# Slot inputs behind the last network, rows and logits in one product, the last gather ahead of a scatter, eight of twelve output banks on VectorE

### What is the reference?

```python
# 1: attention with product features, 4 heads of 32, gives x [4352, 128]
x = num / den
# 2: experts with a capacity of 544 = 4352 / 8 tokens each
logits = x @ w_gate
for idx in np.argsort(-logits.flatten()):     # best pair of token and expert first
    if token is free and the expert has room: assign
for e in range(8):
    y[mask_e] = np.maximum(x[mask_e] @ w1[e], 0) @ w2[e]
# 3: soft experts with 32 slots (4 for each of 8 experts)
l2 = y @ phi                                   # [4352, 32]
d = softmax over tokens of l2
slot_input = d.T @ y                           # [32, 128]
slot_out = two-layer network of each expert on its 4 slots
out = softmax over slots of l2 @ slot_out      # [4352, 128]
```

### What was edited?

Four parts, independent of each other.

1. `ident` and `phi` lie side by side in one tile, `ident_phi`. `outputs` issues one product of 160 columns per block, with `yT`'s block as weights: columns 0 to 127 are the rows, 128 to 159 the logits. Three blocks go to bank 4 and two to bank 5, and `out_rows_ready` rises after each of the banks. `keep_outputs` copies the logits by bank, in nine instructions instead of six.
2. `slot_inputs(0, ...)` is taken out of the last network and issued in four pieces behind it, around `outputs(7)`, `turn_maxima(1, 3)` and `spread_maxima(1, 6)`, in place of twelve `keep_warm` products, of which two stay.
3. POOL issues gather(7) before scatter(5) instead of after it.
4. ScalarE keeps output banks 1, 3, 5 and 11 (one, one, four and two tiles); VectorE takes the other eight.

```diff
@@ -50,7 +50,8 @@
 HI = 2 * BLOCKS
 DIG, BASE = 64, 80
 METS, LISTED = 2 * TILES + 12, 2 * TILES + 24
-L2_COL = P
+OUT_WIDTH = P + SLOTS
+IN_FIRST = 3
 TO_FLOOR = [0.5 ** (s + 1) - 0.5 for s in SHIFTS]
 KAPPA = [(-TO_FLOOR[1], 0.0), (TO_FLOOR[1], 0.0), (0.5 ** (DIGITS[3] + 1), -(0.5 ** (DIGITS[3] + SHIFTS[3] + 1))),
          (TO_FLOOR[3] - TO_FLOOR[4] * 0.5 ** DIGITS[4], 0.0), (TO_FLOOR[4], 0.0), (0.0, 0.0)]
...
@@ -90,7 +91,8 @@
         l2_dram = nc.dram_tensor("slot_logits_by_token", [N, SLOTS], F32, kind="Internal").ap()
 
 
-        ident = sb("ident", [P, P], F32)
+        ident_phi = sb("ident_phi", [P, P + SLOTS], F32)
+        ident, phi_sb = ident_phi[:, 0:P], ident_phi[:, P:P + SLOTS]
         ones_f = sb("ones_f", [P, P], F32)
         ones_b = sb("ones_b", [P, P], BF16)
         warm = sb("warm", [P, 512], BF16)
...
@@ -260,6 +261,8 @@
         OUT_BANKS = [(w, q, list(range(PER_QUAD * q + a, min(PER_QUAD * q + z, TILES))))
                      for w, (a, z) in enumerate(((0, 1), (1, 5), (5, PER_QUAD))) for q in range(4)]
         OUT_BANKS = [bank for bank in OUT_BANKS if bank[2]]
+        BY_SCALAR = [n for n, (w, q, _) in enumerate(OUT_BANKS) if (w, q) in ((0, 1), (0, 3), (1, 1), (2, 3))]
+        BY_VECTOR = [n for n in range(len(OUT_BANKS)) if n not in BY_SCALAR]
         REUSED = {n: [m for m, (w1, q1, _) in enumerate(OUT_BANKS[:n]) if (w1 % 2, q1) == (w % 2, q)]
                   for n, (w, q, _) in enumerate(OUT_BANKS)}
 
...
@@ -390,8 +393,8 @@
                 gather(i - 1, 1)
                 scatter(i - 2, 0)
             gather(PHASES - 1, 2)
+            gather(PHASES, 3)
             scatter(PHASES - 2, 1)
-            gather(PHASES, 3)
             scatter(PHASES - 1, 2)
             scatter(PHASES, 3)
 
...
@@ -546,15 +549,12 @@
             def outputs(k):
 
                 pe.wait_ge(S["y_copied"], k + 1)
-                pe.transpose(psum[0:TAIL, 5, 0:P], yT[:, CAP - TAIL:CAP], ident[:])
                 for b, rows in enumerate(rows_of):
-                    mm = pe.matmul(psum[0:rows, 5, L2_COL + b * SLOTS:L2_COL + (b + 1) * SLOTS],
-                                   yT[:, b * P:b * P + rows], phi_sb[:], start=True, stop=True)
-                mm.then_inc(S["l2_ready"], 1)
-                for b, rows in enumerate(rows_of[:-1]):
-                    bank, at_col = 4, b * P
-                    mm = pe.transpose(psum[0:rows, bank, at_col:at_col + P], yT[:, b * P:b * P + rows], ident[:])
-                mm.then_inc(S["yt_ready"], 1)
+                    bank, at_col = (4, b * OUT_WIDTH) if b < IN_FIRST else (5, (b - IN_FIRST) * OUT_WIDTH)
+                    mm = pe.matmul(psum[0:rows, bank, at_col:at_col + OUT_WIDTH], yT[:, b * P:b * P + rows],
+                                   ident_phi[:], start=True, stop=True)
+                    if b in (IN_FIRST - 1, BLOCKS - 1):
+                        mm.then_inc(S["out_rows_ready"], 1)
 
             def turn_rows(k):
 
...
@@ -689,14 +689,16 @@
                 pe.matmul(psum[:, bank, 0:SLOTS], ones_f[0:SLOTS, :], cdiag[:], start=True, stop=True)\
                     .then_inc(S["cm_spread"], 1)
 
-            def slot_inputs(n, bank, first, end):
-
-                pe.wait_ge(S["exp_ready"], n + 1)
-                for t in range(first, end):
+            def slot_inputs(n, bank, first, end, a, z):
+
+                if a == first:
+                    pe.wait_ge(S["exp_ready"], n + 1)
+                for t in range(a, z):
                     rows, q = rows_of[t % BLOCKS], t % 4
                     mm = pe.matmul(psum[32 * q:32 * q + SLOTS, bank, 0:YW], l2s[0:rows, t, :], ytok[0:rows, t, :],
                                    start=t < first + 4, stop=t >= end - 4)
-                mm.then_inc(S["si_summed"], 1)
+                if z == end:
+                    mm.then_inc(S["si_summed"], 1)
 
             turn_rows(PHASES - 1)
             outputs(PHASES - 2)
...
@@ -708,18 +710,18 @@
             turn_maxima(0, 0)
             products(PHASES, 10, 14)
             spread_maxima(0, 1)
-            products(PHASES, 14, 26)
+            products(PHASES, 14, len(PRODUCTS))
             pe.wait_ge(S["yt_copied"], PHASES + 1)
-            slot_inputs(0, 0, 0, EARLY)
-            products(PHASES, 26, len(PRODUCTS))
+            slot_inputs(0, 0, 0, EARLY, 0, 8)
             outputs(PHASES)
-            keep_warm(2, 3)
+            slot_inputs(0, 0, 0, EARLY, 8, 20)
             turn_maxima(1, 3)
-            keep_warm(2, 3)
+            slot_inputs(0, 0, 0, EARLY, 20, 27)
             spread_maxima(1, 6)
-            keep_warm(2, 6)
+            slot_inputs(0, 0, 0, EARLY, 27, EARLY)
+            keep_warm(2, 2)
             pe.wait_ge(S["yt_copied"], EXPERTS + 1)
-            slot_inputs(1, 7, EARLY, TURN_TILES)
+            slot_inputs(1, 7, EARLY, TURN_TILES, EARLY, TURN_TILES)
             keep_warm(2, 3)
 
             pe.wait_ge(S["part_ready"], 1)
...
@@ -773,7 +775,10 @@
             for n in range(0, len(OUT_BANKS), 2):
                 pair = OUT_BANKS[n:n + 2]
                 for m in [m for j in range(len(pair)) for m in REUSED[n + j]]:
-                    pe.wait_ge(S[("out_copied_v", "out_copied_a")[m % 2]], m // 2 + 1)
+                    if m in BY_SCALAR:
+                        pe.wait_ge(S["out_copied_a"], BY_SCALAR.index(m) + 1)
+                    else:
+                        pe.wait_ge(S["out_copied_v"], BY_VECTOR.index(m) + 1)
                 most = max(len(tiles) for _, _, tiles in pair)
                 for step_no in range(most):
                     for w, q, tiles in pair:
...
@@ -844,30 +849,38 @@
                 t0 = BLOCKS * k
                 return t[:, t0 + first:t0 + first + count] if isinstance(k, int) else t[:, bass.ds(t0 + first, count)]
 
-            def stay_on_chip(k):
-                full = BLOCKS - 1
-                act.copy(at_turn(k, l2s, 0, full),
-                         psum[:, 5, L2_COL:L2_COL + full * SLOTS].rearrange("p (b s) -> p b s", s=SLOTS))
-                act.copy(at_turn(k, l2s, full, 1)[0:TAIL, 0, :],
-                         psum[0:TAIL, 5, L2_COL + full * SLOTS:L2_COL + BLOCKS * SLOTS]).then_inc(S["l2_kept"], 1)
+            first_blocks = psum[:, 4, 0:IN_FIRST * OUT_WIDTH].rearrange("p (b c) -> p b c", c=OUT_WIDTH)
+            later_blocks = psum[:, 5, 0:(BLOCKS - IN_FIRST) * OUT_WIDTH].rearrange("p (b c) -> p b c", c=OUT_WIDTH)
+
+            def first_logits(t):
+                return act.copy(t, first_blocks[:, :, P:OUT_WIDTH])
+
+            def later_logits(t):
+                full = BLOCKS - IN_FIRST - 1
+                act.copy(t[:, 0:full], later_blocks[:, 0:full, P:OUT_WIDTH])
+                return act.copy(t[0:TAIL, full], later_blocks[0:TAIL, full, P:OUT_WIDTH])
 
             def keep_outputs(k):
 
-                full = BLOCKS - 1
                 last = isinstance(k, int) and k == PHASES
-                act.wait_ge(S["l2_ready"], k + 1)
+                act.wait_ge(S["out_rows_ready"], 2 * k + 1)
+                if not last:
+                    act.wait_ge(S["l2_sent"], k + 1)
+                    first_logits(l2_now[:, 0:IN_FIRST])
+                first_logits(at_turn(k, l2s, 0, IN_FIRST))
+                act.wait_ge(S["out_rows_ready"], 2 * k + 2)
+                if not last:
+                    later_logits(l2_now[:, IN_FIRST:BLOCKS]).then_inc(S["l2_now_copied"], 1)
+                later_logits(at_turn(k, l2s, IN_FIRST, BLOCKS - IN_FIRST)).then_inc(S["l2_kept"], 1)
                 if last:
-                    stay_on_chip(k)
-                act.wait_ge(S["l2_sent"], k + 1)
-                act.copy(l2_now[:, 0:full], psum[:, 5, L2_COL:L2_COL + full * SLOTS].rearrange("p (b s) -> p b s", s=SLOTS))
-                act.copy(l2_now[0:TAIL, full, :], psum[0:TAIL, 5, L2_COL + full * SLOTS:L2_COL + BLOCKS * SLOTS])\
-                    .then_inc(S["l2_now_copied"], 1)
-
-                if not last:
-                    stay_on_chip(k)
-                act.wait_ge(S["yt_ready"], k + 1)
-                act.copy(at_turn(k, ytok, 0, full)[:, :, 0:D], psum[:, 4, :].rearrange("p (b d) -> p b d", d=D))
-                act.copy(at_turn(k, ytok, full, 1)[0:TAIL, 0, 0:D], psum[0:TAIL, 5, 0:D]).then_inc(S["yt_copied"], 1)
+                    act.wait_ge(S["l2_sent"], k + 1)
+                    first_logits(l2_now[:, 0:IN_FIRST])
+                    later_logits(l2_now[:, IN_FIRST:BLOCKS]).then_inc(S["l2_now_copied"], 1)
+                act.copy(at_turn(k, ytok, 0, IN_FIRST)[:, :, 0:D], first_blocks[:, :, 0:P])
+                full = BLOCKS - IN_FIRST - 1
+                act.copy(at_turn(k, ytok, IN_FIRST, full)[:, :, 0:D], later_blocks[:, 0:full, 0:P])
+                act.copy(at_turn(k, ytok, BLOCKS - 1, 1)[0:TAIL, 0, 0:D], later_blocks[0:TAIL, full, 0:P])\
+                    .then_inc(S["yt_copied"], 1)
 
             act.wait_ge(S["l2s_zeroed"], 2)
             copy_rows(0)
...
@@ -904,14 +917,14 @@
```

(6 more changed lines are left out.)

11 lines of the change are left out of this document (5 added, 6 removed).

### Where does the old version spend its time?

The page is one execution under the profiler, slowest core; times in us unless marked ns, Lnnn a source line. Parts: engine busy times, 40 slices in busy tenths (PEclk is TensorE's granted clock), DMA queues, the critical chain, the costliest instruction groups (busy, mean ns, idle before and its releaser), DMA issues.

```text
span 341.5 us, 6748 instructions
## 1 busy us (share of the span) xinstructions
PE 295.6 (87%) x2577; PEld 226.4 (66%) x2577; DVE 207.6 (61%) x860; ACT 94.0 (28%) x200; POOL 87.6 (26%) x105
## 2 busy tenths in 40 slices
PE   6999999953334479999999999999999998999992
PEld 3789989942223257777777777777677786755471
DVE  4615287997789858787788787787864002202162
ACT  1312033420000022242251242232332534313345
POOL 5000010000000600631641551452366363302300
PEclk9999999995555559999999999999999998999998
DMA  6999702222003130122131130140142210000207
GB/s 236 404 411 422 301 2 61 63 61 77 3 0 125 32 126 2 33 53 83 33 95 41 34 132 3 33 133 7 29 131 97 65 29 12 6 2 2 65 10 261
DMA packets 15039, 31.72 MB, mean 93 GB/s; under 512 B 2848, under 2 KB 8864, under 8 KB 13984
## 3 DMA queue, kind: packets, MB, share of 16 engines
q1 hardware_dynamic: 11584, 27.46, 22.4%
q0 software_dynamic: 2560, 2.79, 3.2%
q10 hardware_dynamic: 864, 1.05, 0.9%
HBM read 26.28 MB, written 5.01 MB: 92 GB/s over the span
## 4 chain that ended last, share of the span: by engine, by line
PE 71%; DVE 15%; POOL 4%; issue 4%; DMA 3%; ACT 3%; ACTq 0%; SPq 0%; DVEq 0%; POOLq 0%
PE psum L524 18%; PE psum L532 17%; PE psum L419 5%; PE psum L432 5%; PE psum L618 4%; PE psum L403 3%; POOL kq_sb L371 3%; DVE feats L1129 2%; PE psum L551 2%; PE psum L697 2%; PE psum L564 2%; DVE feats L944 1%; PE psum L628 1%; DMA kq_sb<-x_by_token,tokens 1%; DVE x L1042 1%
## 5 line engine op out<-in xcount | busy, mean ns | idle before, releaser
L371 POOL DMA_INDIRECT kq_sb<-x_by_token,tokens x40 | 42.7, 1067 | 114.5 <-DVE tokens L1108 100.7
L834 ACT ACTIVATE v_flat<-psum 128x544 f32<-128x544 f32 x64 | 39.9, 624 | 101.9 <-PE psum L524 101.9
L381 POOL DMA_INDIRECT slot_logits_by_token<-kq_sb,tokens x40 | 39.0, 976 | 63.6 <-ACT kq_sb L863 53.8
L1129 DVE TENSOR_TENSOR feats<-digit_pad,steps 128x640 bf16<-128x640 int16 (+1 forms) x86 | 43.5, 539 | 0.3
L524 PE MATMUL psum<-kq_sb 128*128 128x272 f32 x128 | 39.7, 425 | 0.9 <-ACT kq_sb L827 0.9
L618 PE MATMUL psum<-mask_pad,feats 128*128 128x32 bf16 (+1 forms) x490 | 21.5, 179 | 20.9 <-DVE feats L1129 18.0
L532 PE MATMUL psum<-v_flat,kq_sb 128*128 128x272 f32 x128 | 39.2, 414 | 0.0
L524 PE MATMUL psum<-kq_sb,v_flat 128*128 128x272 f32 x128 | 38.6, 423 | 0.0
L532 PE MATMUL psum<-v_flat 128*128 128x272 f32 x128 | 37.9, 411 | 0.4 <-ACT v_flat L834 0.4
L618 PEld LDWEIGHTS psum<-mask_pad,feats 128*128 128x128 bf16 x490 | 18.7, 99 | 27.7 <-DVE feats L1129 12.8
L944 DVE TENSOR_TENSOR feats<-ab 128x2048 f32<-128x2048 f32 (+1 forms) x10 | 19.6, 1963 | 12.6 <-PE psum L432 7.6
(11 more groups left out here) (233 smaller groups left out, 462.9 us busy)
## 6 DMA issues: line engine op xcount, KB each, us to landing
u_sb<-u SPq DMA_DIRECT2D x8, 1024.0 KB, 19.3
kq_sb<-wts SPq DMA_DIRECT2D x8, 512.0 KB, 4.5
v_flat<-wts SPq DMA_DIRECT2D x8, 512.0 KB, 4.7
kq_sb<-kT SPq DMA_DIRECT2D x4, 512.0 KB, 5.9
v_flat<-v SPq DMA_DIRECT2D x4, 512.0 KB, 6.7
kq_sb<-qT SPq DMA_DIRECT2D x4, 512.0 KB, 8.9
x_by_token<-x SPq DMA_DIRECT2D x4, 512.0 KB, 3.2
out<-x SPq DMA_DIRECT2D x4, 256.0 KB, 2.3
```

Source lines behind the costliest of these rows:

```text
L371: pool.indirect_dma_start(out=xg[0:rows, b, :], out_offset=None, in_=x_dram, in_offset=bass.IndirectOffsetOnAxis(ap=tokens[0:rows, which, ...
L381: pool.indirect_dma_start(out=l2_dram, out_offset=bass.IndirectOffsetOnAxis(ap=tokens[0:rows, which, b:b + 1], axis=0), in_=l2_now[0:rows, ...
L834: act.activation(hT[:, f % 2].rearrange("p (b t) -> p b t", b=2), psum[:, 2 + 2 * (f % 2):4 + 2 * (f % 2), 0:HALF], ACT.Relu)\
L1129: dve.tensor_tensor(above[:, a * P:z * P].rearrange("p (g j c) -> p g j c", j=shape[2], c=side), digit_pad[:, a * side:z * side].rearrange ...
```

### How long did it take before?

| | |
|---|---|
| median of 3 runs | 342.2 us (341.83 to 343.26) |
| profiled execution | 343.21 us, span 341.5 us |
| TensorE, VectorE, ScalarE, POOL busy | 87%, 61%, 28%, 26% of the span |
| mean granted clock of TensorE | 0.915 of 2.4 GHz |
| one phase with a network beside it | about 24.6 us, five of them, 123 to 247 us |
| last product of the last network | about 310 us |
| output products | 331.8 to 334.8 us |

### Faster or slower?

The kernel now needs 1.4% less time.

The changed kernel takes 336.86 us (median of 4 runs, 336.27 to 337.04) beside 342.01 for the kernel before (4 runs, 340.8 to 343.26): 5.15 us less, a ratio of 0.9857 with a 95% interval of 0.9832 to 0.9882. The forecast was 335.7 with a range of 333.5 to 338.4. The profiled execution took 336.27 us, with a span of 334.5.

What follows compares the result with a forecast made beforehand. TensorE, busy 87% of the span, mostly bounds, with a gather wait, dependent steps and ScalarE's output banks. 1.2 + 1.3 + 3.6 + 0.8 = 6.9 us off 343.21 gives 336.3; adjusted for the median, 335.7, range 333.5 to 338.4.

Steps and rivals of the forecast that it cites:

- gather ahead of the scatter: Last gather, 283 us: issued before scatter(5), turn 7's rows land before TensorE asks, ending its wait; 1.2 us.
- low stretch goes with the stop: Last network, 288 to 290 us: granted clock of 0.50 disappears with TensorE's wait for the last gather; 1.3 us.
- slot inputs behind the network: Behind the last network: 4.83 us leave TensorE's path, 1.2 come back uncovered; 3.6 us net, bounds 3.2 to 4.3.
- product per block: `outputs`: five 160-column products take 1.40 us instead of 1.79; the freed 0.4 becomes waiting for `member`, value 0.
- banks: Output: engines finish 2.4 us earlier, but stores meet the DMA rate; 0.8 us, lower bound 0.5, upper 2.4.
- the other case: Last network: no low-clock stretch in the median run, so its 1.3 us can't be gained; 336.6 us.
- The row against it: Stop at 247 to 248.4 us, just as long, was followed by no low stretch: TensorE idle, clock 1.00.
- products 1.40 + 0.1 + 12 x 0.138 = 3.16: From `outputs(7)` to the turn of the maxima, with twelve slot inputs: 3.16 us against 2.51 before, +0.65.
- The piece up to the spread: Slot stage, from the turn of the maxima: seven slot inputs make 0.89 us into 1.04, +0.15.
- The rival of the dear product: `outputs`, eight times: 128 columns cost four times a turn, 0.79 us per block; 353 us in all, chance 0.03.
- The low stretch that comes elsewhere: Low-clock stretch stays or comes at the 247 stop, phase stops or slot stage; 337.1 us, chance 0.18.
- That the gain shows only in part: Gather and slots: restarts or another wait at turn 7 lose half of 4.8 + 2.5 us; 338.5 us, chance 0.08.

Runs made afterwards that it cites:

- experiment 2: Kernel before, profiled again unchanged: 341.35 us; and kernel before with five unused 512-column products in TensorE's wait for the last gather: 341.28 beside 340.89, ratio 1.0011.
- the other split: Changed kernel with early slot inputs cut 6, 6, 7, 16 instead of 8, 12, 7, 8, without the two `keep_warm` products: 338.35 beside 340.89, ratio 0.9921.

### Why was the prediction right, and where it was off?

**By its steps**, the forecast beside what the single parts measured, and what the trace of the changed kernel shows against the first profile of before:

| step | forecast | part alone | trace |
|---|---|---|---|
| gather ahead of the scatter | 1.2 | 1.1, both | 1.21 |
| low stretch goes with the stop | 1.3 | | 1.45 |
| slot inputs behind the network | 3.6 | 3.4 | 3.22 |
| product per block | 0 | 0 | -0.52 |
| banks | 0.8 | 0.6 | 0.28 |
| sum | 6.9 | 5.1 | 5.64 |

In the trace's column the stretch is 3.52 less 2.07 us for the same four products at 2.4 GHz, and the product's cost is 0.26 us behind each of `outputs(5)` and `outputs(6)`; the 0.24 us that it gives back in `outputs(7)` are in the row of the slot inputs. The two profiles' spans differ by 7.0 us; 1.4 of that is there when `turn_rows` stands ahead of `outputs(0)` (144.93 instead of 146.33), almost all of it from the loading stage. It is counted as no part of the change: in the second profile of before that row is at 143.92.

**The step that failed** is "If the stretch goes with the stop, 1.3 us more". Between the two first traces it did go, with 1.45 us, so they alone would have borne the step out. The other runs don't: a second profile of the same kernel before has the stretch elsewhere (246 to 250), three other kernels keep the stop without it, the gather alone gave 1.1 us of the 2.5, and filling the stop gained nothing. The stretch does not belong to this stop; that it comes with the execution alone is likely, with the rival of experiment 2 open. The prediction had named the other case, "without it, the 1.3 can't be gained: 336.6", which is 0.3 from the measured 336.86, and then took a value between. So the forecast lies 1.2 us too low, about what it had given for the stretch, and the range held the result because it priced that case too. The row against it stood in its own: the stop at 247 was as long and had no low stretch behind it. The rule of the Trainium skill on turns (TensorE: Matmul & The Clock Gate, Part 4: PE-mode transpose) was said to agree with that pair of places. The pair changes roles in the second profile, so it bears the rule out no more than it refutes it.

**The gather** was right in mechanism and size: 1.1 us in the medians, with no new wait. The interval of the medians (0.4 to 1.9) is wide; the traces have 1.21. Gather(7) was issued from 265.96 to 271.83 and scatter(5) from 272.13; the forecast had 267.3 and 274.0.

**The slot inputs** were right in their mechanism and 0.2 to 0.4 too high. Up to the last product the trace gives 5.02 us (forecast 4.83). Of the terms that come back, "products 1.40 + 0.1 + 12 x 0.138 = 3.16" is the mis-sized one: from `outputs(7)` to the turn are 3.61 us. Of the 0.45 us that are missing, 0.27 are the five products, 1.67 instead of 1.40, and 0.17 the twelve slot inputs behind them, 1.93 instead of 1.76. Where the product is left out, the same stretch with twelve slot inputs takes 3.85, so the product, though dearer than counted, is cheaper here than what it replaced. The piece up to the spread cost 0.40 instead of 0.15, and the last 0.14 instead of nothing; the first cost 0.35 instead of 0.4. What the forecast had right for these steps is also the path: TensorE's is last in the changed kernel. In the kernel before it need not be: from `outputs(7)` to the first output product its first profile has 21.08 us and its second, with the other path last, 21.56. Against such an execution the same move gives that much more.

**The product** was worth nothing, as forecast, for another reason than forecast. The prediction took 0.28 us for 160 columns from products of 272 and expected TensorE to wait 0.4 us for `member`. The row gives 1.67 / 5 = 0.33, above the straight line's 0.31 that the prediction had as its bound, and the two products behind take 0.19 more. So no time is freed that a wait could take up. Behind `outputs(5)` and `outputs(6)` the nine copies of ScalarE end 0.25 us later than counted, and 0.26 are lost each time; the prediction had -0.1 to 0.1 there. `outputs(7)` gives 0.24 back. A further cost, 0.34 us in C, appears with the product and the moved banks together. The rival of the dear product, at four times a turn, is out: a block costs 0.33, not 0.79. That a turn of this size is not bound by its columns, as was said against it, was not tested.

**The banks.** The bound was the right one: with the end at VectorE and ScalarE, 2.4 us would have come, and 0.6 did, while the stores run flat at about 375 GB/s. The 0.8 came from packing the last five slices of the earlier trace rows at 385; the stretch is packed now, but its start has the hole. In the changed kernel only 0.28 us of it are left (9.75 to 9.47), in the one without the product 0.62.

**The rivals.** The low stretch that comes elsewhere was given 0.18 and 337.1 us, and is nearest to what occurred, though not in the way described: the changed kernel's own profile has none. The stretches in the slot stage of two other kernels (swapping wide `keep_warm` for products of 32 weight columns) are what that rival had named. That the gain shows only in part was given 0.08; gather and slots gave 4.5 of 4.8 us. Its price of 338.5 does not come out of its own terms: half of 4.8 + 2.5 us on top of 335.7 is 339.4.

**What stays open.** What makes the clock fall at one stop in one execution and at another in the next, whether the product has a part in it, and why it falls in slot inputs without any stop, is not settled. That the slot inputs cause the latter is suggested by two profiles and by five runs near 0.897, and by no experiment that turns it on and off. The two profiles are without the product, but two of the five runs are of the other split, which has it; so the product does not keep such runs away. Whether the packet of instructions makes the hole in the stores was not tried either, and why the other split's runs are the longer ones is open.
